# Expert input rows turned by block-wise loads and 32x32 transposes on VectorE

### Which function is being tuned?

```python
def _moe2_ref(x, w_gate, w1, w2):          # x: [4608, 512], 8 experts, w1 [8, 512, 1024], w2 [8, 1024, 512]
    logits = x @ w_gate
    expert_idx = np.argmax(logits, axis=1)
    ...
    for e in range(E):
        mask = expert_idx == e
        h = np.maximum(x[mask] @ w1[e], 0.0)
        out[mask] = gate_w[mask, None] * (h @ w2[e])

def reference(**kwargs):
    attn_out = _attn_ref(...)              # attention over packed keys, 8 x 8 heads, 576 rows of 64
    x = attn_out.transpose(0, 2, 1, 3).reshape(4608, 512)
    x = _moe_ref(x=x, ...)                 # a dense layer 512 -> 1024 -> 512 with SoLU and a layer norm
    return _moe2_ref(x=x, ...)             # the experts
```

### What was edited?

The rows of an expert tile are loaded in five DMAs in place of one: four bring a block of 128 columns each to 32 partitions, so that 32x32 blocks stand where a transpose within blocks needs them, and the fifth brings the two columns of numbers. VectorE then turns the tile in one instruction of 32x32 transposes (e_x_turn) from the first buffer of qb to the second, which ScalarE and VectorE read in place of PSUM. TensorE's e_turn_x is gone. The columns of a row in y_sorted are stored in another order, for which copy_y becomes two ScalarE instructions per dense tile.

```diff
--- before.py
+++ after.py
@@ -53,6 +53,8 @@
 ET0, KS0 = 2 * P, 512 - (S - 512)
 
 HD = D // 2
+QP = P // 4
+LOADS = 5
 WH = HD + E
 WO = 2 * WH
 
@@ -211,7 +213,7 @@
         s_ps = ps[:, 6, 0:2 * P]
         a_ps = ps[:, 7, 0:2 * P]
         b_ps = ps[:, 5, :]
-        x_ps = ps[:, 6, :]
+        x_t = qb[:, 1, 0:D]
         g_ps = ps[:, 7, :]
 
 
@@ -539,10 +541,14 @@
                                         ALU.subtract).then_inc(first_lo_done, 1)
 
             def load_x(row):
-                po.dma_start(qb[:, 0, :], y_dram[bass.ds(row, P), :]).then_inc(e_rows_in, 16)
+                for j in range(4):
+                    po.dma_start(qb[QP * j:QP * j + QP, 0, 0:D].rearrange("p (q c) -> p q c", q=4),
+                                 y_dram[bass.ds(row, P), P * j:P * j + P].rearrange("(q t) c -> t q c", q=4)
+                                 ).then_inc(e_rows_in, 16)
+                po.dma_start(qb[:, 0, D:YC], y_dram[bass.ds(row, P), D:YC]).then_inc(e_rows_in, 16)
 
             def keep_meta(t):
-                po.wait_ge(e_rows_in, 16 * (t + 1))
+                po.wait_ge(e_rows_in, 16 * LOADS * (t + 1))
                 nc.gpsimd.tensor_copy(meta[:, bass.ds(t, 1), :].rearrange("p o c -> p (o c)"),
                                       qb[:, 0, D:YC]).then_inc(meta_kept, 1)
 
@@ -627,7 +633,7 @@
                 next_x(t + 2)
                 scatter(t - 1)
             scatter(last_tile)
-            po.wait_ge(e_rows_in, 16 * (last_tile + 3))
+            po.wait_ge(e_rows_in, 16 * LOADS * (last_tile + 3))
             po.wait_ge(e_out_stored, 16 * (last_tile + 1))
 
 
@@ -765,8 +771,11 @@
                 act.wait_ge(pick_chain, 4 * t + 1)
                 if t < 2:
                     act.wait_ge(gates_turned, 2)
-                nc.scalar.activation(ys[:, q, 0:D].rearrange("p (h c) -> p h c", h=2), y_halves, ACT.Copy,
-                                     scale=small[:, 10 + q:11 + q]).then_inc(y_done, 1)
+                for h in range(2):
+                    mm = nc.scalar.activation(ys[:, q, 0:D].rearrange("p (j k f) -> p k j f", j=4, k=KD)[:, 2 * h:2 * h + 2],
+                                              y_halves[:, h, :].rearrange("p (k j f) -> p k j f", k=KD // 2, j=4),
+                                              ACT.Copy, scale=small[:, 10 + q:11 + q])
+                mm.then_inc(y_done, 1)
 
             def first_hi(k):
 
@@ -777,7 +786,7 @@
             def e_x_hi(t):
                 act.wait_ge(e_x_turned, t + 1)
                 wait(act, e_hidden, t)
-                nc.scalar.activation(xr[:, 0, :], x_ps, ACT.Copy).then_inc(e_x_hi_done, 1)
+                nc.scalar.activation(xr[:, 0, :], x_t, ACT.Copy).then_inc(e_x_hi_done, 1)
 
             k_exp(0)
             in_hi(0)
@@ -1118,9 +1127,17 @@
                 nc.vector.tensor_scalar(lead_i[:, 1:2], lead_f[:, 1:2], -float(CAP), float(E * CAP),
                                         ALU.mult, ALU.add).then_inc(lead_known, 1)
 
+            def e_x_turn(t):
+                dve.wait_ge(e_rows_in, 16 * LOADS * (t + 1))
+                wait(dve, e_x_lo_done, t)
+                if isinstance(t, int) and t == 0:
+                    dve.wait_ge(scores_done, NT)
+                nc.vector.transpose(x_t.rearrange("p (k q t) -> p q k t", k=KD, q=4),
+                                    qb[:, 0, 0:D].rearrange("p (q k f) -> p q k f", q=4, k=KD)).then_inc(e_x_turned, 1)
+
             def e_x_lo(t):
                 dve.wait_ge(e_x_hi_done, t + 1)
-                nc.vector.tensor_tensor(xr[:, 1, :], x_ps, xr[:, 0, :].bitcast(F32), ALU.subtract).then_inc(e_x_lo_done, 1)
+                nc.vector.tensor_tensor(xr[:, 1, :], x_t, xr[:, 0, :].bitcast(F32), ALU.subtract).then_inc(e_x_lo_done, 1)
 
             k_max(0)
             k_sum(0)
@@ -1200,6 +1217,8 @@
                     read_rank(t - 2)
                 if t - 2 == LEAD:
                     lead()
+                if not there(t + 1):
+                    e_x_turn(0)
                 if there(t + 1):
                     sum_s(t + 1)
                 if v is not None:
@@ -1336,6 +1355,7 @@
                 if not isinstance(t, int):
                     e_gate(t - 1)
                     e_out(t - 1)
+                e_x_turn(t + 2)
                 e_h_lo(t)
                 with dve.If(split == 1):
                     e_split_lo(o, other, range(NCH // 2, NCH))
@@ -1345,6 +1365,7 @@
             pick(NT - 2)
             z_lo(NT - 1)
             read_rank(NT - 2)
+            e_x_turn(1)
             e_x_lo(1)
             take_logits(NT - 1)
             pick(NT - 1)
@@ -1353,6 +1374,7 @@
             dve.wait_ge(counted, 1)
             nc.vector.tensor_copy(cnt_i[:], g_ps[:, RK0:RK0 + E]).then_inc(counts_kept, 1)
             tile_rows(lead_e)
+            e_x_turn(2)
             e_x_lo(2)
             expert_order(lead_e)
             e_gate(0)
@@ -1360,6 +1382,7 @@
             tile_experts()
             e_h_lo(1)
             split_tiles()
+            e_x_turn(3)
             e_x_lo(3)
             e_gate(1)
             e_out(1)
@@ -1651,11 +1674,6 @@
                     for k in parts:
                         mm = products(h_ps[:, h, :], xr, k, weights(par), k * F + h * 512, k == 0, k == KD - 1)
                 return mm
-
-            def e_turn_x(t):
-                pe.wait_ge(e_rows_in, 16 * (t + 1))
-                wait(pe, e_x_lo_done, t)
-                turn(x_ps, qb[:, 0, :], KD, e_x_turned)
 
             def e_up(t, o, par, halves=range(F // 512), parts=range(KD)):
                 if halves[0] == 0 and parts[0] == 0:
@@ -1783,8 +1801,6 @@
                 y_down(t - 1, 12, 18)
                 if there(t + 1):
                     turn_a(t + 1)
-                if t == NT - 1:
-                    e_turn_x(0)
                 y_down(t - 1, 18, 24)
                 if u is not None:
                     k_pack(u, t)
@@ -1794,9 +1810,7 @@
             e_up(0, 0, 0, [0])
             rank(NT - 2)
             e_up(0, 0, 0, [1])
-            y_down(NT - 1, 0, 8)
-            e_turn_x(1)
-            y_down(NT - 1, 8, 24)
+            y_down(NT - 1, 0, 24)
             e_turn_h(0)
             e_up(1, 0, 0, [0], range(2))
             rank(NT - 1)
@@ -1804,19 +1818,15 @@
             pe.wait_ge(picked_summed, NT)
             nc.tensor.matmul(g_ps[:, RK0:RK0 + E], one[:], hsum[:], start=True, stop=True).then_inc(counted, 1)
             e_up(1, 0, 0, [1])
-            e_turn_x(2)
             e_down(0, 0, 0)
             e_turn_h(1)
             e_up(2, 0, 0)
-            e_down(1, 0, 0, 0, 16)
-            e_turn_x(3)
-            e_down(1, 0, 0, 16)
+            e_down(1, 0, 0)
             e_turn_h(2)
             pe.wait_ge(tables_done, 1)
             last_tile = pe.value_load(tab_x[0:1, E + 1:E + 2], min_val=NT - 1, max_val=NT + E - 2)
             with pe.Fori(3, last_tile + 1) as t:
                 e_up(t, *tile_weights(t))
-                e_turn_x(t + 1)
                 e_down(t - 1, *tile_weights(t - 1))
                 e_turn_h(t)
             e_down(last_tile, *tile_weights(last_tile))
```

### What does the profiler show before the change?

How to read it: one execution, slowest core, us unless ns; L and a number is a source line. 1 busy time by engine, 2 the same in 40 slices (tenths; PEclk the granted TensorE clock), 3 DMA queues, 4 the chain that set the end, 5 groups by cost and what they waited for, 6 DMA issues and landing times.

```text
span 1003.3 us, 20565 instructions
## 1 busy us (share of the span) xinstructions
PE 965.8 (96%) x5984; PEld 826.4 (82%) x5985; DVE 499.9 (50%) x1229; ACT 408.1 (41%) x735; POOL 279.4 (28%) x638
## 2 busy tenths in 40 slices
PE   5879999999999999999999999999999999999994
PEld 3558888888888988899997788888888888888883
DVE  2755676665676667666737622252352623422221
ACT  4545555554555545454542522252332524222221
POOL 4242222222333322355551211121121221311111
PEclk9989999999999999999999999999999999999998
DMA  9502332232223311611026711142161511111110
GB/s 350 178 1 85 96 95 85 95 96 77 82 65 95 102 37 43 211 47 47 26 64 207 297 42 42 42 159 92 42 209 42 200 51 42 52 42 42 42 42 32
DMA packets 64762, 92.67 MB, mean 92 GB/s; under 512 B 42944, under 2 KB 45120, under 8 KB 64704
## 3 DMA queue, kind: packets, MB, share of 16 engines
q1 hardware_dynamic: 55008, 60.91, 18.7%
q0 software_dynamic: 9120, 29.97, 8.8%
q10 hardware_dynamic: 576, 1.05, 0.4%
HBM read 70.37 MB, written 21.54 MB: 92 GB/s over the span
## 4 chain that ended last, share of the span: by engine, by line
PE 89%; DMA 2%; DVE 2%; ACT 2%; issue 2%; SPq 1%; ACTq 1%; DVEq 0%; POOL 0%; POOLq 0%
PE ps L1603 19%; PE ps L1494 19%; PE ps L1680 19%; PE ps L1501 8%; PE ps L1565 7%; PE ps L1574 4%; PE ps L1536 3%; PE ps L1487 2%; PE ps L1467 2%; PE ps L1442 2%; DMA raw_e<-w_exp 1%; PE ps L1451 1%; DMA qb<-q_t 1%; PE ps L1401 1%; DMA kb<-k_t 1%
## 5 line engine op out<-in xcount | busy, mean ns | idle before, releaser
L1603 PE MATMUL ps<-w_out,zr 128*128 128x264 f32 (+1 forms) x1728 | 231.9, 287 | 0.0
L1603 PEld LDWEIGHTS ps<-w_out,zr 128*128 128x128 f32 x1728 | 217.3, 188 | 14.4 <-issue 11.4
L1494 PE MATMUL ps<-W,xr 128*128 (+1 forms) x912 | 218.0, 394 | 0.9 <-DVE xr L1123 0.9
L1680 PE MATMUL ps<-W,zr 128*128 (+1 forms) x912 | 217.3, 394 | 0.4 <-ACT zr L868 0.4
L1494 PEld LDWEIGHTS ps<-W,xr 128*128 128x128 f32 x912 | 168.2, 188 | 34.8 <-issue 1.1
L1680 PEld LDWEIGHTS ps<-W,zr 128*128 128x128 f32 x912 | 168.4, 188 | 34.2 <-issue 0.7
L1123 DVE TENSOR_TENSOR xr<-ps,xr 128x512 fp32r<-128x512 f32 x39 | 26.9, 691 | 167.4 <-ACT xr L780 167.3
L862 ACT ACTIVATE hbuf<-ps 128x1024 f32<-128x1024 f32 x38 | 39.0, 1027 | 168.5 <-PE ps L1494 161.1
L485 POOL TENSOR_TENSOR small<-half 128x1 f32<-128x1 f32 x78 | 18.2, 234 | 310.8 <-DVE yb L1236 190.7
L868 ACT ACTIVATE zr<-ps 128x512 fp32r<-128x512 f32 x76 | 41.2, 593 | 146.1 <-PE ps L1501 146.1
L489 POOL TENSOR_TENSOR sbuf<-sbuf,msum 128x256 f32<-128x256 f32 x36 | 22.3, 618 | 223.5 <-DVE msum L1028 223.5
(11 more groups left out here) (220 smaller groups left out, 1284.0 us busy)
## 6 DMA issues: line engine op xcount, KB each, us to landing
raw_e<-w_exp SPq DMA_DIRECT2D x48, 512.0 KB, 5.7
qb<-y_sorted POOLq DMA_DIRECT2D x40, 257.0 KB, 3.0
vb<-v_t SPq DMA_DIRECT2D x16, 640.0 KB, 5.5
kb<-k_t SPq DMA_DIRECT2D x16, 576.0 KB, 4.3
qb<-q_t SPq DMA_DIRECT2D x144, 64.0 KB, 3.0
raw_in<-w_moe SPq DMA_DIRECT2D x4, 512.0 KB, 9.6
raw_out<-w_moe SPq DMA_DIRECT2D x4, 512.0 KB, 14.8
y_sorted<-pad SPq DMA_DIRECT2D x4, 257.0 KB, 5.5
```

The lines of the kernel that those rows point to most:

```text
L1494: mm = nc.tensor.matmul(dst, lhs[:, a, k * P:(k + 1) * P], rhs(b, cols), start=(first and n == 0), stop=(last and n == 2))
L1603: mm = nc.tensor.matmul(ps[:, 4 + c, 0:cols], zr[:, a, k * P:(k + 1) * P], w_out[:, b, k, c, 0:cols], start=(n == 0), stop=(n == 3 * KF - 1))
L1680: mm = nc.tensor.matmul(y_ps, zr[:, a, k * P:(k + 1) * P], of(b, KD * F + k * D), start=(n == 0), stop=(n == 3 * KF - 1))
```

### What were the times without the change?

| what | value |
|---|---|
| time, median of 3 runs | 1009.71 us (1009.66 to 1009.94) |
| span of the profiled execution (no device time of its own is given) | 1003.3 us |
| TensorE busy | 965.8 us (96%) |
| VectorE, ScalarE, GpSimd busy | 499.9, 408.1, 279.4 us |
| mean granted TensorE clock | 0.988 |
| the chain that ended last | TensorE 89%, every other part 2% or less |
| TensorE transposes of expert rows (L1501, input qb) | 156, that is 39 tiles of 4, from 511.8 to 978.1 us |
| loads into qb from y_sorted | 40; issue to landing 2.1 / 3.0 / 13.8 us (least, median, most) |
| stretch 900 to 930 us: busy | TensorE 30.00, VectorE 6.63, ScalarE 6.05, GpSimd 6.14 us |
| stretch 720 to 750 us (weights arrive): busy, DMA share | TensorE 30.00, VectorE 15.64, ScalarE 14.29, GpSimd 7.30 us, 0.54 |

### What was expected?

The prediction took TensorE to bound the expert part: 13.7 us saved on transposes over 39 tiles, less 3 us lost at the first tiles, gives 10.7 us and 999.0 us, with a range of 995.5 to 1006.

### What happened to the run time?

The kernel now needs 2.3% less time.

The changed kernel took 985.36 us (median; 984.63 to 988.44), the kernel before 1009.68 us in the same comparison. The ratio is 0.9769, with a 95% interval of 0.9752 to 0.9787: 24.3 us faster, more than twice the 10.7 us forecast.

The account below looks back on a forecast made before the run.

Parts of the forecast that it names:

- TensorE bounds the expert part, and what is added lies beside it: Expert loop: TensorE always busy; added loads and VectorE transpose form a loop of some 10 us, under the 11.9 us step.
- The longer copy of the dense part's output: Dense part: the longer copy_y on ScalarE should hide, with no cost put on it in the forecast.
- The rival, a loop of load and transpose longer than a step: Expert loop: five loads stretch it to 12.5 us against 12.26 over 36 steps, about 1021 us; slower had 0.11.
- Each tile gives back 0.35 us: Expert step: row transposes leave TensorE, saving 0.35 us from their start to the next matmuls; 13.7 us for 39 tiles.
- The first tile costs 2 us, the next ones up to 1 more: First expert tile: solu starts some 3.5 us later behind e_x_turn; TensorE loses about 2 us, perhaps 3 with next tiles.
- Nothing at the end: End of the program: the prediction's sum held no term for any change there.

### Why was the prediction right in its direction and wrong in its size?

The main cause of the gain is that four transposes per tile left the engine that bounds the expert part: a step fell from 12.26 to 11.79 us, and with such transposes put back in 35 steps the kernel took 1003.09 us in place of 985.36. Against the runs of the kernel before in each comparison that is 16.3 us of a gain of 23 to 24. This is the mechanism that was forecast. The second cause, which no term of the sum had, is the end of the program. GpSimd's drain, the instruction with which it closes the program, took 0.64 us in place of 6.37, and the time from the last matmul to the end was 5.7 us in place of 12.3. The runs tie the drain to the number of DMAs that GpSimd issues, which had changed from 114 to 274.

- **TensorE bounds the expert part, and what is added lies beside it.** Right. The VectorE transpose took 0.70 us (0.69 estimated), the five issues 3.0 us, 2.4 us more than one (4 more estimated), and the steps stayed even at 11.79 us (11.9 forecast). The longer copy of the dense part's output hid as well: it took ScalarE 0.83 us in place of 0.68, and the first e_up (the matmuls with an expert's first weights) started no later. The rival, a loop of load and transpose longer than a step, did not appear.
- **Each tile gives back 0.35 us.** This term was too small: 0.47 us, which for 39 tiles makes 18.3 us in place of 13.7. The 0.35 us was the distance from the start of the transposes to the start of the next matmuls. The group behind them took 5.55 us from start to start, and 5.44 us without transposes ahead of it. Its first weight load then lay under the last matmul of e_up, 0.23 us ahead of its own first matmul in place of 0.03, which is the likely reason. A start-to-start distance of one group misses what the group does to its neighbour. The Trainium skill says in "Perfetto Trace Analysis", section "Tensor Engine Instruction (MATMUL, LD_WEIGHTS)", that the ends of TensorE's records are estimated. The overlap of neighbouring groups in this trace fits that without showing it (0.60 us recorded for the four transposes, 0.35 us from start to start).
- **The first tile costs 2 us, the next ones up to 1 more.** The place was wrong, and against the trace of before the size was too small. Solu, the VectorE step of the last dense tile that the new transpose stands ahead of, started 1.4 us later and not 3.5: the five issues took 2.87 us and the rows were there 1.39 us behind them, where 3.2 and 3 had been put. The first e_up started at 514.43, against 514.56 before. The fourth tile paid instead: its rows arrived together with the second expert's weights, 8.8 us after the first issue, TensorE stood 3.6 us (1.75 before), and the next 24 matmuls took 7.36 us in place of 5.75 because the granted clock fell to the lower level behind that wait. From the first to the sixth e_up it took 1.98 us longer, although the transposes of five tiles had left this stretch; with 5 x 0.47 us for them the loss is 4.3 us. How much of that is due to the five loads stays open. At the same place TensorE waited 1.75 and 2.56 us in two traces of the kernel before and 4.0 us with five loads alone, but also 3.83 us with one load and eight more small GpSimd operations behind it.
- **Nothing at the end.** The sum had no term for the end of the program, and this was its largest gap: 6.6 us. In the trace of before the last scatter landed at 996.6 us and the program ended at 1003.3, and between them stood GpSimd's drain of 6.37 us. With five loads per tile alone the drain was 0.65 us, with one load and four tiny DMAs 0.65, with two loads per tile 9.22, and with eight more small GpSimd operations per tile and no more DMAs still 6.37. The kernel with five loads alone was faster than before (ratio 0.9944), with every transpose still on TensorE. That the change came out at a number of DMAs with a short drain is luck: two loads per tile made the drain longer.

In the two traces the terms come to 18.3 us from the transposes and 6.6 us at the end, less some 4.6 us at the first tiles, that is 20.3 us of span. In ratios to the kernel before, the loop's transposes make 16.3 us and the larger number of DMAs 4.0 to 5.7 us, with what was lost at the fourth tile taken off. The transposes of the four tiles ahead of the loop make 4 x 0.47 = 1.9 us by the step's price, as an estimate. Together that is 22.2 to 23.9 us of the 23.3 that the ratio of 0.9769 stands for; each ratio is known to some 2 us.

Two things stay open. What GpSimd does in its drain is not shown. And the traced execution of before was some 4 us shorter than the median of its other executions (1003.3 against 1007.4 us of span), so the two traces show only 20.3 us of the gain. Where the longer executions lost their time is not shown, but the one longer trace with no more DMAs, that with the added GpSimd operations, lost it ahead of the first e_up (2.3 us) and at the fourth tile (3.8 us). If the usual execution of before looks like that, the change cost little or nothing at the fourth tile.

### What carries over to other kernels?

The distance from one group of a saturated engine to the next prices the group without what it does to its neighbours. One whole step with the group and one without it price both, and a run that adds or leaves out the group gives them. Read the end of the program like any other stage: what runs between the last useful work and the last instruction is on the path, and a change in the number of transfers that GpSimd issues moved it by several us in either direction (6.4 us of drain with 114 transfers, 9.2 with 154, 0.65 with 274). Rows that are loaded while new weights arrive can land late (7 to 9 us at the fourth tile here, where the median before was 3.0), and a wait there can cost the clock as well as the time waited.

### What was not expected of the hardware?

- GpSimd's drain at the end: 6.37 us with 114 DMAs issued by it, 9.22 us with 154, 0.64 to 0.65 us with 274, in each trace the same to 0.01 us. With 274, GpSimd paused 3.15 us ahead of its 165th and its 273rd DMA, 108 apart, and 1.1 to 1.2 us ahead of its 114th; with 114 and 154 there was only a pause of some 1.5 us ahead of the 114th. Where the pause of 3.15 us came ahead of the last DMA but one, the drain was short.
- Four 128x128 transposes of float32 on TensorE cost 0.47 us of a step, a quarter of that (0.11 us) in the matmuls behind them; one VectorE instruction of 32x32 transposes over 128x512 float32 took 0.70 us and cost the step nothing.
- A wait of TensorE of 3.6 us was followed by a granted clock of 0.57 over 3.1 us, and the group of matmuls there took 7.36 us, where it took 5.75 before; in the kernel before, the clock stayed at 1.00 after a wait of 1.75 us at that place.
